# Clustered attention and two expert layers: raw q and k turned together, split after the turn, steps dealt out singly

**Trace summary.** How to read it: one execution, slowest core, us unless ns; L and a number is a source line. 1 busy time by engine, 2 the same in 40 slices (tenths; PEclk the granted TensorE clock), 3 DMA queues, 4 the chain that set the end, 5 groups by cost and what they waited for, 6 DMA issues and landing times.

```text
span 674.7 us, 14649 instructions
## 1 busy us (share of the span) xinstructions
PE 648.3 (96%) x5432; PEld 535.1 (79%) x5442; DVE 430.1 (64%) x852; ACT 403.1 (60%) x603; POOL 297.8 (44%) x288
## 2 busy tenths in 40 slices
PE   8889999999999988989999999898999999999995
PEld 5568888888888876569999999554888888788884
DVE  7878888888888866775265454566375365834711
ACT  5568999999999976423333403142367467754722
POOL 4258999998999982022132222101221322422212
PEclk9999999999999999999999999998999999999998
DMA  9301122111112266929679984381726735880111
GB/s 283 96 1 49 49 64 80 49 49 49 48 50 72 51 225 228 395 58 323 227 260 327 344 323 160 117 336 33 280 82 234 281 103 225 298 292 23 37 45 32
DMA packets 46077, 105.89 MB, mean 157 GB/s; under 512 B 5539, under 2 KB 11683, under 8 KB 46016
## 3 DMA queue, kind: packets, MB, share of 16 engines
q1 hardware_dynamic: 38464, 87.65, 37.4%
q0 software_dynamic: 4624, 12.70, 5.7%
q10 hardware_dynamic: 2928, 4.72, 2.1%
HBM read 87.64 MB, written 13.37 MB: 150 GB/s over the span
## 4 chain that ended last, share of the span: by engine, by line
PE 53%; DVE 3%; DMA 2%; issue 1%; ACT 0%; POOL 0%; ACTq 0%; POOLq 0%; DVEq 0%
PE hT_ps_layer L1529 11%; PE y_ps_layer L1589 4%; PE y_ps_layer L1586 4%; PE hT_ps_layer L1565 4%; PE hT_ps_layer L1572 4%; PE y_ps_layer L1581 4%; PE hT_ps_layer L1566 4%; PE y_ps_layer L1540 3%; PE y_ps_layer L1544 3%; PE y_ps_layer L1547 2%; PE x_turn_layer L1515 2%; PE hT_ps_layer L1466 1%; PE rank_ps_layer L1553 1%; DMA x<-x_mid 1%; PE count_ps_layer L1553 1%
## 5 line engine op out<-in xcount | busy, mean ns | idle before, releaser
L441 POOL TENSOR_TENSOR probs_lo<-probs,probs_hi 128x768 f16<-128x768 f32 x89 | 146.2, 1650 | 33.8 <-ACT probs_hi L356 31.7
L568 DVE TENSOR_REDUCE max_halves<-turn 128x1 f32<-128x384 f32 x180 | 94.7, 553 | 32.0 <-PE turn L732 30.3
L348 ACT ACTIVATE probs<-scores 128x768 f32<-128x768 f32 x96 | 79.9, 832 | 11.3 <-PE scores L760 11.2
L356 ACT ACTIVATE probs_hi<-scores 128x768 f16<-128x768 f32 x96 | 80.2, 836 | 1.2 <-PE pv L784 0.9
L1529 PEld LDWEIGHTS hT_ps_layer<-xT_layer,w 128*128 128x128 f32 x640 | 73.0, 192 | 0.9 <-DVE xT_layer L1358 0.2
L1529 PE MATMUL hT_ps_layer<-xT_layer,w 128*128 128x128 f32 x640 | 73.1, 275 | 0.0
L1175 ACT ACTIVATE w_hi<-w 128x1024 fp32r<-128x1024 f32 x64 | 62.5, 1047 | 15.3 <-issue 13.6
L732 PE MATMUL turn<-kB,qB 96*128 96x384 f32 x180 | 68.6, 402 | 1.9 <-DVE max_halves L568 1.6
L1658 POOL DMA_INDIRECT out_dram<-x,y_token_layer x17 | 23.3, 1369 | 99.9 <-ACT x L1203 99.9
L1180 ACT ACTIVATE hT_hi_layer<-hT_ps_layer 128x512 fp32r<-128x512 f32 x20 | 11.9, 597 | 82.7 <-PE hT_ps_layer L1529 82.7
L1408 DVE TENSOR_TENSOR xT_lo_layer<-rank_ps_layer,xT_hi_layer 128x512 fp32r<-128x512 f32 x16 | 11.1, 692 | 74.0 <-ACT xT_hi_layer L1196 71.3
(11 more groups left out here) (259 smaller groups left out, 1535.6 us busy)
## 6 DMA issues: line engine op xcount, KB each, us to landing
w<-in_moe_w_dram SPq DMA_DIRECT2D x32, 2048.0 KB, 10.8
w<-in_v_dram ACTq DMA_DIRECT2D x4, 768.0 KB, 7.1
qk_raw<-in_q_dram SPq DMA_DIRECT2D x16, 192.0 KB, 3.2
qk_raw<-in_k_dram SPq DMA_DIRECT2D x16, 192.0 KB, 3.0
qB<-qA SPq DMA_DIRECT2D x16, 192.0 KB, 2.8
kB<-kA SPq DMA_DIRECT2D x16, 192.0 KB, 3.2
x_src<-x SPq DMA_DIRECT2D x2, 1536.0 KB, 16.2
x_mid<-x SPq DMA_DIRECT2D x2, 1536.0 KB, 18.2
```

The source lines that it names most:

```text
L348: nc.scalar.activation(probs[slot][:].rearrange("p (n c) -> p n c", n=2), sc[kt % 2][:, :, 0:HALF], ACT.Exp, scale=SCALE).then_inc(probs_r ...
L356: nc.scalar.activation(p_hi[slot][:].rearrange("p (n c) -> p n c", n=2), sc[kt % 2][:, :, 0:HALF], ACT.Exp, scale=SCALE).then_inc(probs_re ...
L441: nc.gpsimd.tensor_tensor(p_lo[slot][:], probs[slot][:], p_hi[slot][:], ALU.subtract).then_inc(p_lo_pool, 1)
L568: nc.vector.tensor_reduce(mh[:, u // 2, u % 2:u % 2 + 1], turn[b][:, 0:HALF], AX.X, ALU.max).then_inc(turn_free[b], 1)
```

**Old kernel.**

- measured, three runs: 674.8 us median (674.71 to 678.94)
- profiled execution: span 674.7 us
- TensorE, matmuls: 648.3 us busy (96%)
- TensorE, weight loads: 535.1 us (79%)
- VectorE: 430.1 us (64%)
- ScalarE: 403.1 us (60%)
- GpSimd: 297.8 us (44%)
- first turn of the first expert layer (L1441) on the chain of waits: 268.87 us

**Reference program.**

```python
def _attn_ref(q, k, v, centroids):            # q, k, v: 2 x 8 x 768 x 64; centroids: 8 x 16 x 64
    q_n, k_n, c_n = (a / (norm(a) + 1e-6) for a in (q, k, centroids))
    q_assign = np.argmax(np.einsum('bhsd,hcd->bhsc', q_n, c_n), axis=-1)
    k_assign = np.argmax(np.einsum('bhsd,hcd->bhsc', k_n, c_n), axis=-1)
    mask = q_assign[:, :, :, None] == k_assign[:, :, None, :]
    scores = np.where(mask, scale * q @ k.T, -1e9)
    scores = scores - scores.max(-1)
    attn = np.exp(scores); attn = attn / (attn.sum(-1) + 1e-9)
    return attn @ v
x = _attn_ref(...)                            # as 1536 tokens x 512
x = _moe_ref(x, ...)                          # one of 8 experts for each token, F = 1024
return _moe2_ref(x, ...)                      # again, with a second gate
```

**Modification.** Raw q and k of a head are loaded side by side and turned together in six turns, with no split before. ScalarE rounds the turned block from the `turn` bank to `kq_hi`, VectorE subtracts it from the bank to `kq_lo`, and six transfers place the parts in `QA`, `KA`, `QB` and `KB`. The cluster products read `kq_hi` and `kq_lo` against centroids that lie in both halves. ScalarE takes out both masks of every head. Of the last head's six remainders, which were all VectorE's, tiles 0, 2 and 4 go to GpSimd. The first head's maxima go through the `turn` banks as the others' do. The lists of all engines name each step singly; the mask steps, the maximum's chain and the output are interleaved with other work, and most things lie earlier by up to a head. The diff is cut to its core; of the lists, those of a steady head are shown (for TensorE only the new one).

```diff
-    raw = [sb(f"qk_raw{i}", [P, 2, T * D], F32) for i in range(NB)]
-    natq = sb("q_features", [P, T, 2 * D], F32R)
-    natk = sb("k_features", [P, T, 2 * D], F32R)
+    raw = [sb(f"kq_raw{i}", [P, T, 2, D], F32) for i in range(NB)]
+    kq_hi = sb("kq_hi", [P, S], F32R)
+    kq_lo = sb("kq_lo", [P, S], F32R)
...
-    mh = sb("max_halves", [P, T, 2], F32)
+    mh = [sb(f"max_halves{i}", [P, T, 2], F32) for i in range(2)]
...
+    step_turns = lambda s: [
+        ("x", s + 1, 8), ("x", s + 1, 9), ("x", s + 1, 10), ("x", s + 1, 11), ("a", s + 3, 0), ("b", s + 2, 0),
+        ("a", s + 3, 1), ("x", s + 2, 0), ("x", s + 2, 1), ("x", s + 2, 2), ("x", s + 2, 3), ("x", s + 2, 4),
+        ("m", s + 1, 0), ("x", s + 2, 5), ("x", s + 2, 6), ("x", s + 2, 7)]
...
     def bank_free(pe, kind, h, n=0):
-        if free_before[kind, h, n]:
+        if held_before[kind, h, n] is None:
+            return
+        held, head, half = held_before[kind, h, n]
+        if held == "a":
+            pe.wait_ge(lo_done, 2 * head + half + 1)
+        elif held == "b":
+            pe.wait_ge(q_masks_in, head + 1)
+            pe.wait_ge(k_masks_in, head + 1)
+        else:
             pe.wait_ge(turn_free[turn_uses[kind, h, n] % 2], free_before[kind, h, n])
-        if masks_before[kind, h, n] is not None:
-            pe.wait_ge(masks_in, 2 * masks_before[kind, h, n] + 2)
-
+
+
+    RESTS_BY_DVE = ((15, 1), (15, 3), (15, 5),)
...
+                src = (kd[h], qd[h])
                 for n in range(2):
-                    sp.dma_start(raw[r][:, n, :], src[n]).then_inc(loaded[r], 16)
-
-            def double_hi(h):
-
-                if not live(h):
-                    return
+                    sp.dma_start(raw[r][:, :, n, :], src[n].rearrange("p (t d) -> p t d", d=D)).then_inc(loaded[r], 16)
+
+            def place(h):
+
                 r = h % NB
-                b, _ = use("a", h, 3)
-                sp.wait_ge(turn_free[b], left("a", h, 3))
-                sp.dma_start(QB[r][0:D, :].bitcast(F32), QA[r][0:D, :].bitcast(F32)).then_inc(hi_doubled[r], 16)
-                sp.dma_start(KB[r][0:D, :].bitcast(F32), KA[r][D:2 * D, :].bitcast(F32)).then_inc(hi_doubled[r], 16)
+                if h >= NB:
+                    sp.wait_ge(scored[(T - 1) % 2], (T // 2) * (h - NB) + T // 2)
+                sp.wait_ge(hi_done, 2 * h + 2)
+                sp.dma_start(KB[r][0:D, :].bitcast(F32), kq_hi[0:D, :].bitcast(F32)).then_inc(placed_b[r], 16)
+                sp.dma_start(QB[r][0:D, :].bitcast(F32), kq_hi[D:2 * D, :].bitcast(F32)).then_inc(placed_b[r], 16)
+                sp.dma_start(KA[r][D:2 * D, :].bitcast(F32), kq_hi[0:D, :].bitcast(F32)).then_inc(placed_a[r], 16)
+                sp.dma_start(QA[r][0:D, :].bitcast(F32), kq_hi[D:2 * D, :].bitcast(F32)).then_inc(placed_a[r], 16)
+                sp.wait_ge(lo_done, 2 * h + 2)
+                sp.dma_start(KA[r][0:D, :].bitcast(F32), kq_lo[0:D, :].bitcast(F32)).then_inc(placed_a[r], 16)
+                sp.dma_start(QA[r][D:2 * D, :].bitcast(F32), kq_lo[D:2 * D, :].bitcast(F32)).then_inc(placed_a[r], 16)
...
-            def hi(h):
-                if not live(h):
-                    return
-                r = h % NB
-                act.wait_ge(loaded[r], 32 * (h // NB) + 32)
-                if h > 0:
-                    b, n = use("a", h - 1, 3)
-                    act.wait_ge(turned[b], n + 1)
-                nc.scalar.activation(natq[:, :, 0:D], raw[r][:, 0, :].rearrange("p (t d) -> p t d", d=D), ACT.Copy).then_inc(hi_done, 1)
-                nc.scalar.activation(natk[:, :, D:2 * D], raw[r][:, 1, :].rearrange("p (t d) -> p t d", d=D), ACT.Copy).then_inc(hi_done, 1)
-
-            def evac_a(h, *parts):
-                if not live(h):
-                    return
-                for n in parts:
+            def hi(h, *halves):
+
+                for n in halves:
                     b, m = use("a", h, n)
                     act.wait_ge(turned[b], m + 1)
-                    nc.scalar.activation((QA if n < 2 else KA)[h % NB][:, n % 2 * HALF:(n % 2 + 1) * HALF], turn[b][:, 0:HALF],
-                                         ACT.Copy).then_inc(turn_free[b], 1)
-
-            def evac_b(h):
-                if not live(h):
-                    return
+                    if h > 0 and n == 0:
+                        act.wait_ge(placed_a[(h - 1) % NB], 64 * ((h - 1) // NB) + 64)
+                        act.wait_ge(placed_b[(h - 1) % NB], 32 * ((h - 1) // NB) + 32)
+                        act.wait_ge(logits_done, h)
+                    nc.scalar.activation(kq_hi[:, n * HALF:(n + 1) * HALF], turn[b][:, 0:HALF], ACT.Copy).then_inc(hi_done, 1)
+
+            def masks_q(h):
                 b, m = use("b", h)
                 act.wait_ge(turned[b], m + 1)
-                nc.scalar.activation(QB[h % NB][D:ROWS_MASK, :], turn_h[b][0:2 * C, 0:S], ACT.Copy, scale=MASKED).then_inc(masks_in, 1)
-                if h == 0:
-
-                    nc.scalar.activation(KB[0][D:ROWS_MASK, :], turn_h[b][2 * C:4 * C, 0:S], ACT.Copy).then_inc(masks_in, 1)
+                nc.scalar.activation(QB[h % NB][D:ROWS_MASK, :], turn_h[b][0:2 * C, 0:S], ACT.Copy, scale=MASKED).then_inc(q_masks_in, 1)
+
+            def masks_k(h):
+                b, m = use("b", h)
+                act.wait_ge(turned[b], m + 1)
+                nc.scalar.activation(KB[h % NB][D:ROWS_MASK, :], turn_h[b][2 * C:4 * C, 0:S], ACT.Copy).then_inc(k_masks_in, 1)
...
+                evac_m(s)
+                split_v(s + 1)
+                exp_full(s - 1, 5)
+                exp_high(s - 1, 5)
+                exp_full(s, 0)
+                exp_high(s, 0)
                 exp_full(s, 1)
-                evac_a(s + 2, 2, 3)
                 exp_high(s, 1)
+                hi(s + 3, 0)
                 exp_full(s, 2)
-                hi(s + 3)
                 exp_high(s, 2)
-                exps(s, 3, 4)
-                evac_b(s + 2)
-            run(step)
+                masks_q(s + 2)
+                hi(s + 3, 1)
+                masks_k(s + 2)
+                exp_full(s, 3)
+                exp_high(s, 3)
+                exp_full(s, 4)
+                exp_high(s, 4)
...
-            def lo(h, n):
-                if not live(h):
-                    return
-                nat, at, hi = ((natq, D, 0), (natk, 0, D))[n]
-                pool.wait_ge(hi_done, 2 * h + n + 1)
-                nc.gpsimd.tensor_tensor(nat[:, :, at:at + D], raw[h % NB][:, n, :].rearrange("p (t d) -> p t d", d=D),
-                                        nat[:, :, hi:hi + D].bitcast(F32), ALU.subtract).then_inc(lo_done, 1)
...
+                add_up(s - 2)
                 rest(s, 0)
-                split_v(s)
-                add_up(s - 1)
                 rest(s, 1)
-                lo(s + 3, 0)
                 rest(s, 2)
                 rest(s, 3)
                 rest(s, 4)
-                lo(s + 3, 1)
-            run(step)
+                split_v(s + 2)
+                rest(s, 5)
...
+            def lo(h, *halves):
+
+                for n in halves:
+                    b, _ = use("a", h, n)
+                    dve.wait_ge(hi_done, 2 * h + n + 1)
+                    nc.vector.tensor_tensor(kq_lo[:, n * HALF:(n + 1) * HALF], turn[b][:, 0:HALF],
+                                            kq_hi[:, n * HALF:(n + 1) * HALF].bitcast(F32), ALU.subtract).then_inc(lo_done, 1)
...
+                maximum(s, 5)
+                masks(s + 1, 1)
+                maximum(s, 6, 7)
+                masks(s + 1, 2)
+                maximum(s, 8, 9)
+                masks(s + 1, 3)
+                maximum(s, 10)
+                masks(s + 1, 4)
+                maximum(s, 11)
+                masks(s + 1, 5, 6)
+                chain(s, 0)
+                lo(s + 2, 0)
+                chain(s, 1)
+                out(s - 2, 0)
+                chain(s, 2)
+                out(s - 2, 1)
+                chain(s, 3, 4, 5)
+                out(s - 2, 2)
+                chain(s, 6)
+                out(s - 2, 3)
+                lo(s + 2, 1)
+                maximum(s + 1, 0, 1, 2, 3, 4)
+                masks(s + 2, 0)
...
-            def turn_a(h, n):
-                if not live(h):
-                    return
-                if n % 2 == 0:
-                    pe.wait_ge(lo_done, 2 * h + n // 2 + 1)
-                nat = natq if n < 2 else natk
-                b, _ = use("a", h, n)
-                bank_free(pe, "a", h, n)
-                for t in range(T // 2):
-                    ins = nc.tensor.transpose(turn[b][0:2 * D, t * P:(t + 1) * P], nat[:, T // 2 * (n % 2) + t, :].bitcast(F32), ident[:])
-                ins.then_inc(turned[b], 1)
-
-            def assign(h, of_k):
-
-                if not live(h):
-                    return
+            def turn_cen():
+                pe.wait_ge(cen_done, 13)
+                for part in range(2):
```

(385 more changed lines are left out.)

694 lines of the change are left out of this document (324 added, 370 removed), and 13 rows, old and new, of tables (first_turns, last_turns).

**After the run.** New time over old: 1.0771, so slower.

The kernel takes 733.79 us (median of four runs, 727.12 to 739.19) against 675.59 us before (four runs, 674.71 to 678.94): 1.0771 times as long, with a 95% interval of 1.0729 to 1.0813. The ratio compares the undisturbed runs of both, here 727.12 and 729.37 us. The profiled execution spans 725.2 us.

A forecast was written before the change was run, and what follows sets the result against it. The prediction took TensorE, busy for all 25.00 us from 105 to 130 us, to set the pace. Gains of 8 us in steady heads, 3 at the start and 2 at the end sum to 13: 662 us, range 655 to 671.

The forecast's parts named there:

- all engines stay under the new TensorE sum, 14.1 us: In steady heads, ScalarE, GpSimd and VectorE need no more time a head than TensorE's new 14.1 us.
- 0.6 us less a head: In steady heads, six of TensorE's twelve turns of q and k go, saving 0.60 us a head.
- about 3 us: At the start, the cost of placements, set with short load pieces against savings there, leaving 3 us gained.
- The way to the other side: TensorE waits behind VectorE's queue as a turn bank is held, about 1 us per head: 680 us; no separate chance.
- Steady heads: Some thirteen steady heads, each 0.6 us shorter on TensorE, gain 8 us.
- The end: Three of the last head's six remainders go to GpSimd beside VectorE, and outputs are dealt out: 2 us gained.
- The start: Splitting after the turn spares a 1.0 us subtraction and single steps fill gaps, against placements and short loads: 3 us gained.

**Why the prediction was wrong.**

The forecast was 662 us: 8 us from fewer turns in the steady heads, 3 at the start, 2 at the end. The kernel took 733.8 us.

**The main cause is a ring through two buffers, which the forecast did not look for.** The turned parts of a head lie in one pair of buffers, and ScalarE may round the next head only when all six placements of this one have landed. These placements may start only when the last scores of the head three back are done. TensorE reaches those scores only after the turn that waits for that rounding and for the remainder made of it. Over nine rounds the mean was 7.53 us of transfers, 1.14 us of rounding and subtraction and 9.88 us of TensorE work: 18.55 us where a head took 14.67 before. With a second pair of buffers for the turned parts ("two pairs" below), and no transfer, step or order changed, the kernel took 668.8 us and a head 13.74 us; with a fourth set of the placed tiles instead it took 674.6 us and a head 13.73 us. In the changed kernel a head took 18.61 us on the mean. Both waits are needed for the loss, as either cut ends it.

**The step that failed** is the one from "all engines stay under the new TensorE sum, 14.1 us" to 0.6 us less a head. The sums of work were about right: TensorE, ScalarE, GpSimd and VectorE do have room below 14.1 us a head, as the two kernels with the ring cut show. But a sum of busy time bounds a head only if no chain from one head back to the same point of the next is longer. The placements of "about 3 us" were set down as a cost at the start, and in the steady heads at nothing. Six of them in a row, issued about 0.6 us apart and landing 3 to 5 us later, take 7.2 to 8.7 us, and they stood in a loop between two buffer waits.

**The clock made it dearer.** TensorE stood 0.6 to 3.1 us at the turn in each of the nine rounds, 1.8 on the mean, and after it came, in seven of them, a stretch in which it ran partly at the lower of its two levels, 1.2 GHz. The cluster products show it, by the distances between starts, after a wait of 3.08 us and in the changed kernel's first ones, at the full clock:

```profile
125.23 0.39 PE L917 MATMUL cluster_logits_ps<-centroids_T,kq_hi 128*128 128x64 f32 x1
125.43 0.40 PE L917 MATMUL cluster_logits_ps<-centroids_T,kq_lo 128*128 128x64 f32 x1
125.65 0.40 PE L917 MATMUL cluster_logits_ps<-centroids_T,kq_hi 128*128 128x64 f32 x1
```
```profile
11.51 0.28 PE L917 MATMUL cluster_logits_ps<-centroids_T,kq_hi 128*128 128x64 f32 x1
11.62 0.28 PE L917 MATMUL cluster_logits_ps<-centroids_T,kq_lo 128*128 128x64 f32 x1
```

These are 0.21 us against 0.11. From the turn to the next placement a round took 10.8 us at a granted clock of 0.68 and 7.8 us at 1.00; the mean of the nine was 9.88. So about 2.1 of the 4.87 us lost a head were the clock's, by this estimate, and 2.8 the ring's own. With matmuls of zeros put into the wait the clock stayed at 1.00 and a head still took 16.89 us (profiled span 716.2 us, without the zeros 725.2); in six of nine heads the zeros lasted 0.4 to 1.0 us longer than the wait, so they did not win all of the clock's share. The Trainium skill, "TensorE: Matmul & The Clock Gate", section "HAM oscillation — how this bites in real kernels", describes a loop that waits for a transfer in each round and starts each round at the low clock. The traces here agree for most rounds: 0.75 to 0.89 granted in most stretches of attention from 80 us on, and 1.00 once the wait is gone. But two of the nine rounds ran at 1.00 after their wait, and what decided it is not shown: one of them came after a wait of 1.58 us, and the lowest clock (0.58, 12.2 us to the next placement) after one of 1.59.

**The way to the other side was named at the right place, with the wrong reason and size.** It said that TensorE would wait behind VectorE's queue, 1 us a head, 680 us in all (1 us over thirteen heads on top of 662 gives 675). TensorE did wait for VectorE's remainder (22.7 us over twelve turns, up to 3.9 each), but VectorE itself had stood idle 37.1 us for ScalarE's rounding, and ScalarE for the last of the six transfers. The row names the last link, not the cause.

**Steady heads: the right sign once the ring is cut, and more than forecast.** The forecast took 0.6 us off a head; with two pairs of buffers it is 14.67 - 13.74 = 0.93 us, or 8.4 us over nine heads. How this divides between fewer turns, the work moved off ScalarE and GpSimd, and the new lists was not taken apart. With two pairs TensorE was busy 49.4 and 49.7 us in two stretches of 50 us, so it does set the pace as the forecast said.

**The end: the sum came out, by luck.** From the maxima of head 13 to the expert layers the kernel took 44.05 us before, 40.9 after and 40.7 with two pairs: 3 us gained, where 2 were forecast. But they lie in the two heads before the last stretch: from the maxima of head 13 to those of head 15 it took 27.89 us before, 24.03 after and 23.84 with two pairs. The forecast's reason was that three of the last head's six remainders go to GpSimd, and these come behind the maxima of head 15. From there to the expert layers it took 16.16 us before, 16.9 after and 16.9 with two pairs: nothing gained, 0.7 us lost. VectorE's last remainder began 11.5 us after those maxima before the change and 11.4 after it, each time on ScalarE's exponentials, and then ran 1.77 us where it had run 0.96.

**The start: the wrong sign.** 3 us of gain were forecast. The first scores came 12.1 us later, and the maxima of head 4 came 19.5 us later; with two pairs these are 10.0 and 5.1 us. Part of it is thus the ring. Of the rest the cause is not settled. With two pairs and q and k loaded in pieces of 1536 bytes instead of 256 the first scores came at 36.2 us where they came at 37.7, so it is not mainly the loads. The Trainium skill, "DMA: Bandwidth & Descriptors", section "Why small descriptors are slow (HBM only)", says that each small piece from HBM carries a fixed overhead, and the traces agree: in the otherwise unchanged kernel the loads landed after 3.7 and 4.3 us in long pieces and after 4.2 and 4.9 in short ones. Before the change, where fewer transfers went ahead of them, it was 3.0 and 3.2, so the pieces are less than half of that difference. Issuing the first placement at 9.17 instead of 12.18 us won nothing: the first scores came at 40.7 us. What the traces show in all these kernels is that ScalarE's list asks for the third quarter of v only after the rounding of head 1 (19.94 us in the changed kernel, 14.55 with two pairs, 6.57 before), and VectorE waits for it ahead of the first head's maxima:

```profile
25.38 1.75 DVE L606 TENSOR_REDUCE v_top<-w 128x1 f32<-128x1536 f32 x1 [3.62 <-DMA w<-in_v_dram]
27.05 1.01 DVE L672 TENSOR_REDUCE max_halves<-turn 128x1 f32<-128x384 f32 x2
```

In the kernel before the same reduction ran at 15.41 us, and the first maxima at 19.52. This wait was not taken out in a run, so its share stays open. So do those of two other things that no run separated: the DMA engines were busy 0.98 of the time from 20 to 30 us, where it was 0.28 before, and TensorE's clock was 0.66 from 20 to 40 us, where it was 1.00. The clock of the start also moves whole executions: head 0 to head 1 took 15.4 us in the changed kernel and with two pairs, where 1.00 was granted from 45 to 55 us, and 20.1 us in the profiled run with a fourth set of placed tiles, where it was 0.50.

**The whole of the corrected kernel.** With two pairs attention ended 6.6 us earlier than before the change: 5.1 lost up to head 4, 8.4 gained in nine steady heads, 3.3 gained from head 13 on. The forecast of 13 us is missed mainly at the start.

**What to carry to other kernels.**

When a change adds a transfer between two on-chip buffers, write down for each buffer who must be done before it is filled again, and follow these waits round to the same step of the next round. The sum along that loop, with issue and landing of every transfer in it, bounds a round as much as the busiest engine does. A single buffer at one end and a ring that is just deep enough at the other can be harmless each and a loop together; one more buffer at either end brought the profiled span from 725.2 us to 666.8 and 675.5 here. And where TensorE is full, count for a new wait in each round more than the wait: here 4.87 us a head were lost, about 2.1 of them because of the clock after it. Last, look for a forecast gain in the stretch where its reason lies; the 3 us at the end of attention were real but stood elsewhere.

**What was not expected of the hardware.**

Six transfers of 192 KB within the chip took 7.2 to 8.7 us from the first issue until the next engine went on. In the longest round there were about 0.6 us between issues, once 1.25, and then 4.9 us from the last issue (117.50) to the engine that waited for it (122.38). Over the whole round the DMA engines look far from full (share 0.32 from 113.7 to 134.3 us), but while the six transfers and the two loads issued right behind them were under way they were busy 0.75 of the time, and 0.92 from 118 to 120 us. So both the issues in a row and the full DMA engines may set the time, and no run here separates them. Sixty-four columns in a cluster product cost no more than 32 had: 0.11 us between starts at the full clock, and 0.67 us for six before.
